# Back products by token rows in chunks 1 to 4, with the gate's columns beside w_out

## What was changed

Chunks 1 to 4 use the row form of `back` too, with the eight columns of w_out w_gate beside w_out, so that the same product gives the logits. x2T, its copies and `output_tile` remain for chunk 0 alone. The product w_out w_gate is formed in chunk 0, after hidden(0, 6), (0, 9) and (0, 12), from w_outT loaded in three pieces through one buffer (a load waits for the product before it). The rows take a fourth bank, so the hidden products of chunks 1 to 4, and those of chunk 0 from f = 6 on, have one bank. The last two back products of chunks 1 to 4 are issued after hidden(c + 1, 0) and hidden(c + 1, 1). Keys have three buffers instead of four, the whole values two; their loads wait for earlier users. q is gone: g is made in place.

```diff
-        wout_h = sb("wout_h", [P, NF, DM], F32R, one)
+        wout_h = sb("wout_h", [P, NF, DM + E], F32R, one)
...
+        def hidden_bank(c, f):
+            if c == 0:
+                return banks[3 + (f % 2 if f < SPLIT_H else 0)]
+            if c == 1:
+                return banks[4 if f == 1 else 3]
+            if c < LAST:
+                return banks[3]
+            return banks[3 + (f % 2 if f > 2 else 0)]
...
             def load_keys(c, b):
+                sp.wait_ge(diag_ready, B * c + b - KEYS + 1)
+                sp.wait_ge(kpad_ready, B * c + b - KEYS + 1)
...
+            def load_gate(k):
+                wait(sp, gate_done, k)
+                sp.dma_start(woT[:], w_outT[k * P:(k + 1) * P]).then_inc(woT_loaded, 16)
...
             load(2, 0)
+            load_gate(0)
             load_next_heads(1, 1)
+            load_whole(1, 3)
             load(2, 1)
             load_next_heads(1, 2)
+            load_gate(1)
             load_next_heads(1, 3)
+            load_whole(2, 0)
             load(2, 2)
+            load_gate(2)
...
+            def back_rows(c, f):
+                pe.wait_ge(gl_ready, NF * c + f + 1)
...
+                cols = DM if c == LAST else DM + E
                 for b in range(B):
+                    if f == 0 and c > 1:
+                        pe.wait_ge(x2n_ready, B * (c - 1) + b + 1 + OUT_PRE)
+                        pe.wait_ge(logits_ready, B * (c - 1) + b + 1 + OUT_PRE)
                     rows = slice(b * P, (b + 1) * P)
+                    mm = product3(rows_bank(c, b)[:, 0:cols], gh_of(c, f)[:, rows], gl_of(c, f)[:, rows],
+                                  wout_h[:, f, 0:cols], wout_l[:, f, 0:cols], f == 0, f == NF - 1 and c < LAST)
                 mm.then_inc(out_done, 1)
...
             def chunk(i):
                 for f in range(NF):
                     hidden(i, f)
...
+                    if i == 0 and f in (SPLIT_H, SPLIT_H + 3, SPLIT_H + 6):
+                        gate_product((f - SPLIT_H) // 3)
...
                     if f >= 2:
                         back(i, f - 2)
+                    elif i > 1:
+                        back(i - 1, NF - 2 + f)
...
-                back(i, NF - 2)
-                back(i, NF - 1)
+                if i == 0:
+                    back(0, NF - 2)
+                    back(0, NF - 1)
```

More of the change, by code:

```diff
@@ L32 @@
 OUT_PRE = 1
+KEYS = 3
+SPLIT_H = 6
 def build(nc, rT, kT, rN, kN, v, wT, uR, w_in, w_out, w_outT, alpha, w_gate, w1, w2, out):
@@ L81, in build @@
         ident, wg = id_wg[:, 0, 0:P], id_wg[:, :, P:P + E]
+        idle_s, idle_m = id_wg[:, 0, 0:P // 2].bitcast(BF16), id_wg[:, 0:2, 0:P].bitcast(BF16)
         logits = sb("logits", [P, NT, E])
@@ L100, in build @@
         win_l = sb("win_l", [P, KD, F], F32R, one)
-        wout_h = sb("wout_h", [P, NF, DM], F32R, one)
[L102 to L105, removed]
+        wout_h = sb("wout_h", [P, NF, DM + E], F32R, one)
+        wout_l = sb("wout_l", [P, NF, DM + E], F32R, one)
+        rn = sb("rn", [P, KEYS, DM], F32, one)
+        kn = sb("kn", [P, KEYS, DM], F32, one)
+        vn = sb("vn", [P, 2, DM], F32, one)
         vs = sb("vs", [P, B, 2, DM], F32, one)
@@ L118, in build @@
         x2n = sb("x2n", [P, 2, DM], F32, one)
-        q = sb("q", [P, 2, TB], F32, one)
-        idle_b = sb("idle_b", [P, TB], BF16, one)
-        down = q[:, 0].rearrange("p (h t) -> p h t", h=H)
+        woT = sb("woT", [P, F], F32, one)
+        wc = sb("wc", [P, B, P], F32, one)
+        wcT = woT[:, 0:TB]
+        down = both_odd[:, 0]
         alpha_sb = sb("alpha_sb", [P, NF], F32, one)
@@ L130, in build @@
         ended = ExitStack()
[L131 to L134, removed]
+        sb("below_rn", [P, (2 * KD * F + 2 * NF * (DM + E) + 8 * H * HT)], F32, ended)
         kept_h = sb("kept_h", [P, NF - 2 - KEPT, TB], F32R, ended)
@@ L190, in build @@
         w_loaded, pads_set, vs_set, consts_set = sem("w_loaded"), sem("pads_set"), sem("vs_set"), sem("consts_set")
[L191 removed]
+        tables, tables_step, down_ready = sem("tables"), sem("tables_step"), sem("down_ready")
+        wc_hi, wc_lo, pick_set = sem("wc_hi"), sem("wc_lo"), sem("pick_set")
         knpow_done, knpow_ready, rpow_placed = sem("knpow_done"), sem("knpow_ready"), sem("rpow_placed")
@@ L197, in build @@
         v_loaded = [sem(f"v_loaded{b}") for b in range(B)]
+        vn_loaded = [sem(f"vn_loaded{b}") for b in range(2)]
         rk_scaled, kpad_ready = sem("rk_scaled"), sem("kpad_ready")
@@ L276, in weights @@
                 return both
-            return (g[:], q[:])[b // 2].rearrange("p d (h t) -> p d h t", h=H)
+            return g[:].rearrange("p d (h t) -> p d h t", h=H) if b == 1 else both_odd
         def padded(c, b):
@@ L313, in gl_of, with keys, hidden_free, rows_bank @@
             return kept_l[:, f - KEPT] if c == LAST and KEPT <= f < NF - 2 else gl[:, f % 2]
-        def rows_bank(b):
-            return banks[(7, 0, 1, 2)[b]]
+        def keys(c, b):
+            return (B * c + b) % KEYS
+        def hidden_bank(c, f):
[6 more added lines that the diff above has]
+            return banks[3 + (f % 2 if f > 2 else 0)]
+        def hidden_free(c, f):
+            alone = f > 0 and hidden_bank(c, f) is hidden_bank(c, f - 1) or f == 0 and c > 0 and hidden_bank(c, 0) is hidden_bank(c - 1, NF - 1)
+            return NF * c + f - (0 if alone else 1)
+        def rows_bank(c, b):
+            return banks[(7 if c == LAST else 4, 0, 1, 2)[b]]
+        def wc_columns(a):
+            return a.rearrange("p m (t r) -> p t m r", t=B)[:, :, :, HALF // 2 - E:HALF // 2]
+        def beside(w):
+            return w[:, :, DM:DM + E].rearrange("p (t m) e -> p t m e", t=B)
         def count_bank(p):
@@ L366, in load_values, with load_whole @@
                     sp.dma_start(vs[halves(j), b, j], v[bass.ds(c, 1), halves(j), b].rearrange("a t d -> (a t) d")).then_inc(v_loaded[b], 16)
-                sp.dma_start(vn[:, b], v[bass.ds(c, 1), :, b].rearrange("a t d -> (a t) d")).then_inc(v_loaded[b], 16)
+            def load_whole(c, b):
+                wait(sp, diagv_ready, B * c + b - 1)
+                sp.dma_start(vn[:, b % 2], v[bass.ds(c, 1), :, b].rearrange("a t d -> (a t) d")).then_inc(vn_loaded[b % 2], 16)
+            def load_gate(k):
+                wait(sp, gate_done, k)
+                sp.dma_start(woT[:], w_outT[k * P:(k + 1) * P]).then_inc(woT_loaded, 16)
             def load(c, b):
@@ L400, in _ @@
             load_values(0, 0)
+            load_whole(0, 0)
             load_values(0, 1)
+            load_whole(0, 1)
             load_next_heads(0, 0)
@@ L405, in _ @@
             load_values(0, 3)
+            load_whole(0, 2)
+            load_whole(0, 3)
             sp.dma_start(alpha_sb[:], alpha).then_inc(consts_loaded, 16)
@@ L410, in _ @@
             load_next_heads(0, 3)
-            for b in range(1, B):
-                load(1, b)
+            load(1, 1)
+            load_whole(1, 0)
+            load(1, 2)
+            load_whole(1, 1)
+            load(1, 3)
             load_next_heads(1, 0)
+            load_whole(1, 2)
             load(2, 0)
+            load_gate(0)
             load_next_heads(1, 1)
+            load_whole(1, 3)
             load(2, 1)
             load_next_heads(1, 2)
+            load_gate(1)
             load_next_heads(1, 3)
+            load_whole(2, 0)
             load(2, 2)
+            load_gate(2)
             load_next_heads(2, 0)
+            load_whole(2, 1)
             load(2, 3)
@@ L423, in _ @@
                 for b in range(B):
-                    store(i - 1, b)
+                    if i == 1:
+                        store(0, b)
+                    elif b == 0:
+                        for rows in range(B):
+                            store(i - 1, rows)
                     load_next_heads(*following(i + 1, b))
+                    load_whole(*following(i + 1, b, 2))
                     load(i + 2, b)
[L427 to L436, removed]
+            for rows in range(B):
+                store(NCH - 3, rows)
+            load_next_heads(NCH - 1, 1)
+            for b in range(2):
+                load_whole(NCH - 1, b + 2)
             for c in range(NCH - 2, NCH):
@@ L486, in own_products @@
                 pool.wait_ge(rows_loaded[b], 32 * c + 32)
-                nc.gpsimd.tensor_tensor(rn[:, b], rn[:, b], kn[:, b], ALU.mult).then_inc(rk_prod, 1)
+                at = keys(c, b)
+                nc.gpsimd.tensor_tensor(rn[:, at], rn[:, at], kn[:, at], ALU.mult).then_inc(rk_prod, 1)
                 pool.wait_ge(rk_prod, B * c + b + 1)
-                nc.gpsimd.tensor_tensor(rn[:, b], rn[:, b], u_sb[:], ALU.mult).then_inc(rku_ready, 1)
+                nc.gpsimd.tensor_tensor(rn[:, at], rn[:, at], u_sb[:], ALU.mult).then_inc(rku_ready, 1)
             def padded_keys(c, b):
@@ L521, in first_decay @@
             def first_decay(b):
-                pool.wait_ge(v_loaded[b], 48)
```

(165 more changed lines are left out.)

30 lines of the change are left out of this document (10 added, 20 removed).

## What the kernel has to compute

```python
for t in range(S):                       # 1: linear attention, 8 heads of 48
    cur = einsum('bhd,bhe->bhde', u * k[t], v[t])
    y[t] = einsum('bhd,bhde->bhe', r[t], state + cur)
    state = w * state + einsum('bhd,bhe->bhde', k[t], v[t])
h = x @ w_in                             # 2: middle layer, 384 -> 2048 -> 384
g = maximum(h, 0) + alpha * minimum(h, 0)
x2 = g @ w_out
logits = x2 @ w_gate                     # 3: 8 experts, each takes 384 tokens,
...                                      #    greedily by the largest logits
out[mask] = maximum(x2[mask] @ w1[e], 0) @ w2[e]
```

## Where the time went without the edit

| what | value |
|---|---|
| time, median of 3 | 797.39 us (797.34 to 798.95) |
| profiled execution's span | 796.7 us |
| PE busy | 771.1 us, 97% of the span |
| DVE busy | 501.5 us, 63% |
| POOL busy | 473.1 us, 59% |
| ACT busy | 220.1 us, 28% |
| PE on the chain that ended last | 84% |
| granted TensorE clock, 40 to 520 us | 1.00 |

### One profiled run, no edit

How to read it: one execution, slowest core, us unless ns; L and a number is a source line. 1 busy time by engine, 2 the same in 40 slices (tenths; PEclk the granted TensorE clock), 3 DMA queues, 4 the chain that set the end, 5 groups by cost and what they waited for, 6 DMA issues and landing times.

```text
span 796.7 us, 15969 instructions
## 1 busy us (share of the span) xinstructions
PE 771.1 (97%) x6317; PEld 649.0 (81%) x6317; DVE 501.5 (63%) x1047; ACT 220.1 (28%) x453; POOL 473.1 (59%) x469
## 2 busy tenths in 40 slices
PE   6899999999999999999999999998999999999996
PEld 4578888888888888888888788765987989989996
DVE  8887766555656666666654334477887878876221
ACT  1333322111211111112111211203244354353451
POOL 6899985555555555554654322406666775775971
PEclk8999999999999999999999999999999999999998
DMA  8875522212122222222103000015523605417501
GB/s 212 227 205 155 152 77 71 64 60 68 55 66 70 71 64 70 65 64 69 31 11 150 30 31 1 0 40 189 190 80 140 211 13 216 162 57 264 173 15 46
DMA packets 47081, 78.32 MB, mean 98 GB/s; under 512 B 6304, under 2 KB 32032, under 8 KB 46624
## 3 DMA queue, kind: packets, MB, share of 16 engines
q1 hardware_dynamic: 38352, 59.42, 23.2%
q10 hardware_dynamic: 5584, 8.46, 3.8%
q0 software_dynamic: 3072, 9.44, 3.4%
HBM read 67.85 MB, written 9.44 MB: 97 GB/s over the span
## 4 chain that ended last, share of the span: by engine, by line
PE 84%; DVE 10%; issue 2%; DMA 1%; POOL 1%; ACT 1%; POOLq 0%; SPq 0%; DVEq 0%; ACTq 0%
PE bank L1410 24%; PE bank L1412 22%; PE bank L1411 22%; PE bank L1427 3%; PE bank L1461 3%; PE bank L1444 2%; PE bank L1520 2%; PE bank L1677 2%; PE bank L1575 2%; DVE grid L1296 1%; PE bank L1736 1%; DVE both L929 1%; PE bank L1480 1%; POOL gl L539 1%; DMA xg<-x2rows,idx 1%
## 5 line engine op out<-in xcount | busy, mean ns | idle before, releaser
L539 POOL TENSOR_TENSOR gl<-g,gh 128x512 fp32r<-128x512 f32 x80 | 107.5, 1344 | 158.5 <-ACT gh L717 158.5
L1072 DVE TENSOR_SCALAR q<-bank,alpha_sb 128x512 f32<-128x512 f32 x96 | 71.9, 749 | 141.6 <-PE bank L1412 141.4
L717 ACT CAST gh<-g 128x512 fp32r<-128x512 f32 x80 | 49.7, 621 | 284.8 <-PE bank L1412 251.1
L1410 PE MATMUL bank<-xTh,win_h 128*128 128x512 f32 x288 | 113.4, 394 | 0.3 <-DVE xTl L965 0.3
L1412 PE MATMUL bank<-xTh,win_l 128*128 128x512 f32 x288 | 112.3, 390 | 0.0
L1411 PE MATMUL bank<-xTl,win_h 128*128 128x512 f32 x288 | 112.2, 390 | 0.0
L1410 PE MATMUL bank<-gh,wout_h 128*128 128x512 f32 x240 | 99.6, 415 | 1.1 <-DVE vs L956 0.5
L1412 PE MATMUL bank<-gh,wout_l 128*128 128x512 f32 x240 | 94.1, 392 | 0.0
L1411 PE MATMUL bank<-gl,wout_h 128*128 128x512 f32 x240 | 93.8, 391 | 0.0
L641 POOL TENSOR_TENSOR w1l<-raw,w1h 128x384 fp32r<-128x384 f32 x64 | 64.6, 1010 | 35.2 <-ACT w2h L798 35.1
L1410 PE MATMUL bank<-xeh,w1h 128*128 128x384 f32 x192 | 69.7, 363 | 0.0
(11 more groups left out here) (239 smaller groups left out, 1584.8 us busy)
## 6 DMA issues: line engine op xcount, KB each, us to landing
raw<-w SPq DMA_DIRECT2D x32, 768.0 KB, 8.4
rt<-rT SPq DMA_DIRECT2D x48, 96.0 KB, 2.8
vs<-v SPq DMA_DIRECT2D x48, 96.0 KB, 2.9
vn<-v SPq DMA_DIRECT2D x24, 192.0 KB, 2.9
x2rows<-x2n SPq DMA_DIRECT2D x24, 192.0 KB, 1.9
kt<-kT SPq DMA_DIRECT2D x44, 96.0 KB, 2.4
kn<-kN SPq DMA_DIRECT2D x20, 192.0 KB, 2.4
rn<-rN SPq DMA_DIRECT2D x20, 192.0 KB, 2.7
```

Of the source, the lines that this page charges most:

```text
L539: nc.gpsimd.tensor_tensor(gl[:, f % 2], g[:, f % 2], gh[:, f % 2].bitcast(F32), ALU.subtract).then_inc(gl_ready, 1)
L717: nc.scalar.copy(gh[:, f % 2], g[:, f % 2]).then_inc(gh_ready, 1)
L1072: nc.vector.tensor_scalar(q[:, f % 2], h, 0.0, alpha_sb[:, f:f + 1], ALU.min, ALU.mult).then_inc(q_ready, 1)
L1410: nc.tensor.matmul(o, a_h, b_h, start=first, stop=False)
```

## Timing with the edit

Change in run time: +3.3%.

The changed kernel takes 824.5 us (median of 5, 820.5 to 825.4) against 797.4 us: 1.033 times the time before, 95% interval 1.031 to 1.035, so 27 us slower. The forecast was 809 us, at most 815.

A forecast was written before the change was run, and what follows sets the result against it. TensorE, busy without a gap through the middle chunks, was taken as the bound: 797.4 - 11.5 + 5.5 + 7.5 + 9.5 + 2 = 810.4 us, set at 809.0 because some waits may overlap, range 799 to 815.

The forecast's parts named there:

- The side: Whole kernel: slower than before by over 0.2%, at a chance of 0.85.
- the price of the three loads: First chunk: gate weights through one buffer arrive late for their products, some 3 us for the second, 6.5 for the third.
- the boundaries: End of four chunks: the next chunk's first hidden product must wait for xTl, 1.9 us each, 7.5 us.
- the exchange of work: Middle chunks: sixteen output tiles removed save 11.5 us; 64 back products, each 0.08 to 0.09 us slower, lose 5.5 us.
- the one middle bank: Hidden products left with a single bank: adds about 1.5 us where VectorE is late.
- the last chunk's evictions: Row evictions in the last chunk: add 0.5 us.

## Review

### Why the prediction was wrong

The side was right, the size too small: 11.6 us slower were forecast (809 us, 799 to 815), 27 us were measured (824.5 us), outside the range.

The main cause of the 27 us is the three loads of w_outT, the gate's weights, in the first chunk. TensorE waits 17.1 us for them in order, and runs at half clock behind each wait. With only the loads moved to earlier places in the queue the kernel took 804.6 us, 19.9 us less. With the waits filled by idle matmuls it took 818.0 us, so about 6.5 us are the clock's.

- **The failed step: the price of the three loads, 9.5 us in all** (none for the first, 3 us for the second, and 6.5 us for the third, which "starts near 101 us and lands after 4.9 us or more"). The order was read rightly, the second load behind the heads and the third behind load(2, 2) and the diagonal, though four issues and not five stand between the diagonal and the third load (2.1 us, 2.6 us forecast). The sizes were not. 4.9 us was the quickest of three loads that were issued together with no other traffic; the other two took 7.0 and 9.0 us. In chunk 0, with weights and keys on their way, 9.2, 7.7 and 7.2 us passed from issue to use. So the second wait was 5.8 us and not 3, the third 8.2 and not 6.5, and the first, counted as nothing, was 3.1: 17.1 us in all. Bounds from a busy stretch would have been the right ones. The Trainium skill, page "DMA: Bandwidth & Descriptors", section "Rules for kernel authors", advises issuing a DMA early and waiting on its semaphore late; the trace agrees, with 19.9 us for the earlier places alone.
- **A missing term: the clock.** The sum took a wait as costing its length. The granted clock was 1.00 in the middle chunks before; after the three waits it was 0.50 for some microseconds, matmuls 0.43 us apart and not 0.23. That is some 6.5 us, which filling the waits brought back. The Trainium skill, page "TensorE: Matmul & The Clock Gate", section "Part 1: The HAM clock gate", has the throttled state as the default, which activity releases. By that rule a wait can bring the throttled state back, and the trace agrees, with 0.50 behind each of the three.
- **Right: the boundaries, 7.5 us forecast.** The prediction had it that the last two back products of a chunk no longer cover the making of xTl, the last piece of the next chunk's input. The trace showed four waits of 1.7 us, 6.9 us. What makes xTl late has two parts that the prediction did not name. Having ScalarE make xTh, which xTl needs, before the chunk's last gh brought 2.4 us and cleared only the last boundary; at the other three VectorE's mask and diagonal stood in front of xTl as well. With VectorE's order changed too, chunks 1 to 4 took 7.2 us less than in the changed kernel (320.6 against 327.8). VectorE's order alone was not run.
- **Right: the exchange of work.** Sixteen output tiles less (11.5 us forecast) against 64 row products that take 0.08 to 0.09 us more each (5.5 us). The sum fits chunks 2 and 3: 4 x 0.7 saved, 16 x 0.08 lost, 1.7 waited, together +0.2 us, and 0.2 to 0.3 was measured. Chunk 1 hands two back products of 2.1 us on and still has chunk 0's tiles: 14 x 0.08 + 1.7 - 4.1 = -1.3, measured -1.2.
- **Open: the one middle bank (1.5 us forecast) and the last chunk's evictions (0.5 us).** In the changed kernel's own profile TensorE waits for neither. A wait for g at that bank shows only in the kernels edited further: 1.2 us with the waits filled, 1.7 us with earlier loads (with or without xTh made earlier), 2.3 us with xTh made earlier alone, and 2.9 us with VectorE's order changed as well. So the size was near where the wait appeared, and in the changed kernel it did not appear.
- **The gate products** only moved, from chunk 5 (2.4 us shorter, though two back products came in and four output tiles went) to chunk 0, at about 1 us each at full clock. That was rightly left out of the sum.

By rows of the changed kernel, with the clock's share from the filled waits: 17.1 (waits) + 6.5 (clock) + 6.9 (boundaries) + 5.1 (row products, 64 x 0.08) - 11.2 (tiles, 16 x 0.7) = 24.4 us, of 27.1 measured. Of the other 2.7 us, 1.4 lie behind the last hidden product in the profile (285.77 us against 284.34); the rest was not traced.

What stays open: behind the last hidden product the changed kernel and its edits took 284.1 to 288.8 us in single profiles, against 284.3 before, part of it in waits for gathered rows (1.7 to 2.6 us, and 1.1 before) and, in the longest, in a lower granted clock. No run isolated that, and it may be scatter.

### What to carry to other kernels

When a change puts a load into a stretch where the critical engine is full, price it by transfers of that stretch and by its place in the issuing queue, and issue it as early as its buffer allows. The waits of 2.9 us and more on TensorE cost more than their length here, so look at the granted clock behind such a wait. Work at the end of a stage that seems only to be moved may have been what hid a chain on other engines. So follow that chain through the program order of each engine in it, since clearing one engine's order may leave the next one's.

### What the runs showed of the hardware that was not expected

- Waits of 3.1, 5.8, 8.2 and, in one run, 2.9 us of TensorE between dense products were followed by a granted clock of 0.50 (1.2 GHz). Waits of 1.6 and 1.7 us were not, nor were two of 2.3 and 2.4 us in the run with xTh made earlier (1.00 from 70 to 84 us).
- A row product's matmul of 392 columns starts about 0.178 us after the one before, one of 512 columns 0.228 us (each with new weights). By these two figures, as an estimate, a column more costs 0.42 ns and each matmul some 0.015 us whatever its columns. Twelve of the first hold 2% more columns than nine of the second and take 4% longer.
- Three loads of 1 MB issued together, with nothing else moving (chunk 4 of the kernel before), landed after 4.9, 7.0 and 9.0 us. One such load took 7.2 to 9.2 us from issue to use in the loading stretch of the first chunk.
